# Landing loads issued from the ScalarE queue, and the two score tiles of a pair handled one step apart

## The diff under test

`land` and the wait in it move from SyncE to ScalarE: it is called at step u+6 of ScalarE's program, after the fills' evacuation and ahead of that step's exponential. And where `masked` and `exponentials` of an even tile and of the odd one behind it ran together in the even step, the odd one now runs at the start of the next step, ahead of that step's evacuation.

```diff
@@ -362,11 +362,6 @@
                 return [([x[:, p, CW - n : CW] for x in OT[1]], bank[:, 0:n]), ([x[:, p, S:SP] for x in OT[0]], bank[:, n : n + TAIL])]
             return [([x[:, p, COLS[h]] for x in OT[b % 2]], bank[:, 0 : CHUNK[h]])]
 
-        def weighed_before(eng, st, shift, p, s):
-
-            if p or st[1] + shift:
-                need2(eng, "o_mm", st, shift + p - 1, order_of((1 - p, half_of(s)), False) + 1)
-
         def out_bank_last(i):
             return SC[:, (2, 3, 0, 1, 2)[i], :]
 
@@ -377,11 +372,9 @@
         def bank(n):
             return SC[:, 2 + n % 2, :]
 
-        def together(n, turn):
-
-            if n >= UNITS or unit(n, turn)[1] % 2:
-                return []
-            return [n] if unit(n, turn)[1] == NS - 1 else [n, n + 1]
+        def second(n, turn):
+
+            return unit(n, turn)[1] % 2 == 1
 
         def keys_of(s):
 
@@ -703,15 +696,6 @@
                 for a in range(4):
                     sp_.dma_start(to[a], PX[nth % 4][a * 32 : (a + 1) * 32, 0 : 4 * w].rearrange("c (b x) -> c b x", b=4)).then_inc(px_out[nth % 4], 16)
 
-            def land(st, shift, k):
-
-                nth, (p, s) = nth_turned(st, shift, k), unit(TWOS[k][0], False)
-                sp_.wait_ge(px_out[nth % 4], 64 * (nth // 4 + 1))
-                weighed_before(sp_, st, shift, p, s)
-                to = landing(k)
-                blocks = 4 if s == NS - 1 else 8
-                sp_.dma_start(to.rearrange("p b j c -> p b (j c)"), pt_dram[nth % 20, :, 0 : blocks_of(k)].rearrange("p (b x) -> p b x", b=blocks)).then_inc(pt_in[nth % 4], 16)
-
             def batch(st, first=False, last=False, more=True):
                 if more:
                     need2(sp_, "ylo_g", st, 1, KT)
@@ -723,10 +707,6 @@
                     for k, shift in twos_at(n, 3, first, last):
                         if not (last and shift == 0):
                             write_turned(st, shift, k)
-
-                        j, of = (k - 1, shift) if k else (9, shift - 1)
-                        if (j, of) != (9, -1) if first else not (last and of == 0):
-                            land(st, of, j)
 
             for o in y_out:
                 sp_.wait_ge(o, 16 * (B + 3))
@@ -1017,6 +997,20 @@
                     ins = act.copy(to[0], x)
                 ins.then_inc(sems["othi_a"], 1)
 
+            def weighed_before(st, shift, p, s):
+
+                if p or st[1] + shift:
+                    need2(act, "o_mm", st, shift + p - 1, order_of((1 - p, half_of(s)), False) + 1)
+
+            def land(st, shift, k):
+
+                nth, (p, s) = nth_turned(st, shift, k), unit(TWOS[k][0], False)
+                act.wait_ge(px_out[nth % 4], 64 * (nth // 4 + 1))
+                weighed_before(st, shift, p, s)
+                to = landing(k)
+                blocks = 4 if s == NS - 1 else 8
+                act.dma_start(to.rearrange("p b j c -> p b (j c)"), pt_dram[nth % 20, :, 0 : blocks_of(k)].rearrange("p (b x) -> p b x", b=blocks)).then_inc(pt_in[nth % 4], 16)
+
             def gate_exp(st, shift):
                 need2(act, "gate_v", st, shift, 2)
                 act.activation(gate[:], gate[:], ACT.Exp).then_inc(sems["gexp_a"], 1)
@@ -1029,6 +1023,8 @@
 
             def batch(st, first=False, last=False):
                 for n in range(STEPS_LAST if last else UNITS):
+                    if n < UNITS and second(n, last):
+                        exponentials(st, n, last)
                     if fill_at(n - 1, st, first, last):
                         f, shift = fill_at(n - 1, st, first, last)
                         fill_hi(st, shift, f, bank(n - 1))
@@ -1040,10 +1036,13 @@
                         u, _ = lagging(n, T_LAG, True, last)
                         p, s = unit(u, last)
                         act.wait_ge(p_t, u + 1)
-                        weighed_before(act, st, 0, p, s)
+                        weighed_before(st, 0, p, s)
                         act.copy(kept(u, last), kept_from(u, last)).then_inc(pt_a, 1)
-                    for u in together(n, last):
-                        exponentials(st, u, last)
+                    for k, shift in twos_at(n, 6, first, last):
+                        if not (last and shift == 0):
+                            land(st, shift, k)
+                    if n < UNITS and not second(n, last):
+                        exponentials(st, n, last)
                     if n == 0 and first:
                         gate_exp(st, 0)
                     if n == GATES_AT[1] and not last:
@@ -1427,11 +1426,13 @@
 
             def batch(st, first=False, last=False):
                 for n in range(STEPS_LAST if last else UNITS):
+                    if n < UNITS and second(n, last):
+                        masked(st, n, first, last)
                     if fill_at(n - 1, st, first, last):
                         f, shift = fill_at(n - 1, st, first, last)
                         fill_lo(st, shift, f, bank(n - 1))
-                    for u in together(n, last):
-                        masked(st, u, first, last)
+                    if n < UNITS and not second(n, last):
+                        masked(st, n, first, last)
                     for w, shift in weighed(n - 1, first, last):
                         sums_lo(st, shift, w, last and shift == 0)
                     for k, shift in twos_at(n, 1, first, last):
```

## What the kernel has to compute

```python
# linear attention per head (softmax over q's columns and over k's rows), then
mu, var = mean(x), mean((x - mu) ** 2)
x = x + relu((x - mu) / sqrt(var + 1e-6) * g_ln @ w_ch1) @ w_ch2      # 512 -> 2048 -> 512
# then four causal heads as experts, the best two per token weighted by a gate
for e in range(4):                       # x is (8, 576, 512), head size 64
    q, k, v = x @ wq[e], x @ wk[e], x @ wv[e]
    a = softmax(causal(q @ k.T / 8))     # 576 x 576
    out += gate[e] * (a @ v @ wo[e])
```

## Where the time went without the edit

| | us |
|---|---|
| median of 3 (1241.59 to 1244.57) | 1242.39 |
| the profiled execution, its time / its span | 1244.57 / 1242.8 |
| PE busy in the span | 1210.0 (97%) |
| DVE busy | 674.3 (54%) |
| ACT busy | 381.0 (31%) |
| POOL busy | 227.0 (18%) |

### Its profile

How to read it: one execution, slowest core, us unless ns; L and a number is a source line. 1 busy time by engine, 2 the same in 40 slices (tenths; PEclk the granted TensorE clock), 3 DMA queues, 4 the chain that set the end, 5 groups by cost and what they waited for, 6 DMA issues and landing times.

```text
span 1242.8 us, 19269 instructions
## 1 busy us (share of the span) xinstructions
PE 1210.0 (97%) x7064; PEld 1007.5 (81%) x7064; DVE 674.3 (54%) x1713; ACT 381.0 (31%) x862; POOL 227.0 (18%) x252
## 2 busy tenths in 40 slices
PE   8999999999999999999999999999988999999998
PEld 7877888888888888888888888888877788887875
DVE  5786365365365365366356323321368776776662
ACT  4462131131131122121221201112244454455554
POOL 3533000000000000000000000002176465446221
PEclk9999999999999999999999999999999999999999
DMA  8741460370370270280270140160247777887652
GB/s 184 181 107 39 119 98 5 103 113 5 85 133 5 73 145 6 72 144 3 75 141 5 39 102 1 35 151 2 57 131 211 216 208 200 248 248 198 169 162 77
DMA packets 346320, 133.45 MB, mean 107 GB/s; under 512 B 242544, under 2 KB 330608, under 8 KB 346224
## 3 DMA queue, kind: packets, MB, share of 16 engines
q1 hardware_dynamic: 345696, 132.18, 44.4%
q10 hardware_dynamic: 528, 0.00, 0.0%
HBM read 72.49 MB, written 42.86 MB: 93 GB/s over the span
## 4 chain that ended last, share of the span: by engine, by line
PE 86%; DVE 5%; SPq 4%; DMA 2%; ACT 2%; issue 1%; POOL 0%; DVEq 0%; ACTq 0%
PE hb L1472 31%; PE yb L1560 31%; PE sc L1472 12%; PE ob L1718 4%; PE pa L1489 3%; SPq L704 2%; DMA pt<-turned 2%; PE pa L1480 1%; PE sc L1684 1%; PE tb L1684 1%; SPq L556 1%; DVE px L1401 1%; PE tb L1696 1%; DMA vsb<-in_v_dram 1%; ACT prob L1028 0%
## 5 line engine op out<-in xcount | busy, mean ns | idle before, releaser
L1273 DVE SCALAR_TENSOR_TENSOR hid_lo<-hb,hid_hi 128x512 fp32r<-128x512 f32 x144 | 99.5, 691 | 383.2 <-ACT hid_hi L917 383.2
L917 ACT ACTIVATE hid_hi<-hb 128x512 fp32r<-128x512 f32 x144 | 85.8, 597 | 614.7 <-PE hb L1472 614.7
L1560 PE MATMUL yb<-hid_hi,w_hi 128*128 128x512 f32 x576 | 226.6, 393 | 2.4 <-DVE hid_lo L1273 2.4
L1472 PE MATMUL hb<-xn_hi,w_hi 128*128 128x512 f32 (+1 forms) x580 | 228.2, 393 | 0.0
L1472 PE MATMUL hb<-xn_lo,w_hi 128*128 128x512 f32 (+1 forms) x580 | 225.3, 388 | 0.0
L1472 PE MATMUL hb<-xn_hi,w_lo 128*128 128x512 f32 (+1 forms) x580 | 225.2, 388 | 0.0
L1560 PE MATMUL yb<-hid_hi,w_lo 128*128 128x512 f32 x576 | 224.4, 390 | 0.0
L1560 PE MATMUL yb<-hid_lo,w_hi 128*128 128x512 f32 x576 | 224.1, 389 | 0.0
L1472 PEld LDWEIGHTS hb<-xn_hi,w_hi 128*128 128x128 f32 x580 | 108.9, 188 | 25.6 <-issue 2.2
L1560 PEld LDWEIGHTS yb<-hid_hi,w_hi 128*128 128x128 f32 x576 | 108.1, 188 | 24.9 <-issue 2.8
L1472 PEld LDWEIGHTS hb<-xn_hi,w_lo 128*128 128x128 f32 x580 | 109.0, 188 | 22.7
(11 more groups left out here) (216 smaller groups left out, 1819.7 us busy)
## 6 DMA issues: line engine op xcount, KB each, us to landing
qx<-in_q_dram SPq DMA_DIRECT2D x32, 288.0 KB, 5.5
ksb<-in_k_dram SPq DMA_DIRECT2D x8, 1024.0 KB, 5.8
vsb<-in_v_dram SPq DMA_DIRECT2D x32, 256.0 KB, 4.8
stage<-in_moe_w_ch_dram SPq DMA_DIRECT2D x16, 512.0 KB, 3.8
xn_lo<-ksb SPq DMA_DIRECT2D x128, 64.0 KB, 2.0
y_scratch<-ysb SPq DMA_DIRECT2D x32, 256.0 KB, 2.9
ysb<-xsb SPq DMA_DIRECT2D x128, 64.0 KB, 2.1
out_dram<-osb SPq DMA_DIRECT2D x32, 256.0 KB, 4.3
```

What stands on the lines that cost most here:

```text
L917: act.activation(HID[f % 2][0][:], hb[f % 2][:], ACT.Relu).then_inc(sems["hhi_a"], 1)
L1273: dve.scalar_tensor_tensor(out=lo[:], in0=hb[f % 2][:], scalar=0.0, in1=plain(hi[:]), op0=ALU.max, op1=ALU.subtract).then_inc(sems["hlo_v" ...
L1472: ins = pe.matmul(dst, l, r, start=(n == 0), stop=(n == len(terms) - 1))
L1560: ins = pe.matmul(yb[j][:], l, r, start=(f == 0 and m == 0 and not first), stop=(f == FT - 1 and m == 2), skip_group_check=True)
```

## Forecast, written ahead of the run

The prediction took TensorE to bound stage two and summed 1242.4 us before, less 5 for earlier landings, plus 1.5 for ScalarE's delay, to 1238.9 us, range 1232 to 1248.

## Measured

Change in run time: +0.91%.

The changed kernel takes 1253.78 us (median of 4, 1253.05 to 1255.27) against 1242.20 us before (1241.59 to 1244.57): a ratio of 1.0091, 95% interval 1.0074 to 1.0109. It is slower by 11.6 us. The execution that was profiled took 1249.75 us; it is the quickest of the changed kernel's five, and that of the kernel before (1244.57 us) is its slowest, so the two traces differ by 5.2 us, about half of the loss.

The account below looks back on a forecast made before the run.

Parts of the forecast that it names:

- What bounds stage two, and the ceiling: Stage two: TensorE bounds it; gain capped at 9.3 us of landed-weight waits and a little of 2.0 us behind ScalarE's evacuations.
- The landings start about 1 us earlier: Landing loads on ScalarE: start about 1 us earlier, each of six weight waits loses up to 1 us, about 5 us off.
- ScalarE's delay mostly absorbed, 1.5 us in all: ScalarE issuing loads and waiting for writes: 1 us delay for some groups, mostly absorbed, about 1.5 us back through late evacuations.
- The order on VectorE changes no work: VectorE's masks: reciprocal and transpose of single-tile groups come ahead of one mask, same work, nothing counted.
- The way to the other side: ScalarE's landing wait delays exponentials, VectorE and TensorE's banks, 0.3 us for each of some 65 landings: about 1251 us; slower given 0.25.

## Afterwards

### Why the prediction was wrong

**The cause of the outcome.** The change makes the kernel 11.6 us slower, 1253.8 instead of 1242.2 us, and both of its halves cost. Moving the landing loads to ScalarE, with nothing else changed, costs 4.2 us (ratio 1.0034). A kernel in which ScalarE only waits for those writes and issues nothing loses 3.5 us (1.0028), so the wait in ScalarE's in-order stream is enough for a loss of this size. Splitting the tile pair over two steps, with nothing else changed, costs 5.3 us (1.0043), and leaving the first of the eight batches unsplit brings that down to 1.6 us (1.0013): it is the odd tile coming late, above all where VectorE and ScalarE are the chain. The two ratios multiply to 1.0077 against 1.0091 (1.0074 to 1.0109) for the whole.

The prediction was 1238.9 us: 5 us off for earlier landings, 1.5 us on for ScalarE's delay, nothing for the new order on VectorE. For these three the runs show no gain, 3.5 us and 5.3 us lost.

**What bounds stage two, and the ceiling.** The claim was that TensorE bounds stage two (the eight batches of experts, 18 steps each) and that only the 9.3 us of waits for landed weights could be gained. This held for the later batches, where PE was busy for 39.46 of 40.7 us. It was taken from such a batch and used for all. In the stretch from 898 to 966 us, which holds the first batch, PE was busy for only 59.31 of 68 us before the change: of the chain that ended last, 22.7 us of this stretch are on VectorE and 6.4 us on ScalarE, against 26.5 us on TensorE, and the change acts there too. From the start of stage two to the last weighted products of the first batch it took 70.8 us before and 77.2 us after; the next six batches' 241.5 us became 243.6.

**The landings start about 1 us earlier: right, and it didn't help.** In one later batch, the landing was issued 4.0 us after its write's last issue before the change (1061.03 to 1065.05) and 3.2 us after it (1065.08 to 1068.31). PE's waits for the weights fell by 7.3 us, from 9.3 to 2.0; the prediction counted 5. But the waits for VectorE's low parts and maxima and for ScalarE's evacuations grew by more: all of PE's waits from 800 us on rose from 19.1 to 22.8 us. Nor does any run show the 5 us in its time: with the landings on ScalarE the kernel lost 4.2 us, and with the wait alone, where no landing comes earlier, 3.5 us.

**ScalarE's delay mostly absorbed, 1.5 us in all: mis-sized.** The prediction had 1 us for some groups. The trace has 31.4 us of ScalarE standing for writes in 17 waits, up to 3.5 us each, and 45.3 us with the landings moved alone. Most of it was absorbed, as predicted, in part because ScalarE had stood for TensorE's products at these places anyway. But ScalarE's busy share of a half did not make the rest free: the exponential or cast behind the wait is one that VectorE needs next, and TensorE after it. The wait alone, 3.5 us, is what the runs give for this term.

The Trainium skill (DMA: Bandwidth & Descriptors, Issuing engines are not separate DMA queues) says that issuing from another engine saves only the sequencer's time for the issue, since all run on the same DMA engines. The traces agree for the reads: the 384 KB landings took a median of 4.6 us from SyncE's queue and 4.5 us from ScalarE's. The writes did not all stay as they were. Those of 128 KB took a median of 2.5 us to land before, 3.9 us in the changed kernel and 3.4 us with the landings moved alone, but 2.7 us with ScalarE only waiting. Why, and what it adds to ScalarE's wait, no run isolates.

**"The order on VectorE changes no work: nothing counted."** This is the step that failed outright; the runs show 5.3 us in its place. The work is the same, but the order decided what overlaps. The gate arithmetic had run on VectorE while ScalarE took both exponentials; with the odd tile's mask behind it, VectorE did the gates first and then stood 1.25 us for ScalarE. With the odd tile moved further back, behind the bank evacuation, the kernel lost 8.3 us instead of 5.3.

**The way to the other side.** The prediction's strongest rival named the wait in ScalarE spreading to VectorE and the banks, with 1251 us. Its mechanism is right for about half of the outcome. Its time, 3 us short, is near by luck, since the other half is the split, which it didn't name; and its own sum does not give it: 0.3 us for each of 65 landings (the trace has 70) is 19.5 us, and less the 5 us of gain that is 1257 us. The range ended at 1248 and did not even hold the rival's time.

**The clock.** Over the four timed executions of the changed kernel the mean granted clock was 0.990, 0.995, 0.993 and 0.990, 0.992 in the mean, against 0.9954 in the mean of 42 executions of the kernel before. If TensorE were the limit all through, 0.0034 less of 1250 us would be 4 us; that is an estimate of a part of the 11.6 us, not one beside it, and no run isolates it. ScalarE's wait alone cost 3.5 us with a mean clock of 0.996, so the clock is not needed for that half. The Trainium skill (TensorE: Matmul & The Clock Gate, Terms) puts the penalty at the throttled time times the share of the clock that is held back, half of it at the lower level; by that rule the estimate is the same 4 us.

Within the profiled executions the clock moves time from one stretch to another. In the first batch it was 0.91 in the changed kernel and 0.98 before, and PE was busy 4.2 us longer for the same work; over the whole of both executions it was 0.995, since in the one before it was lower in the last batch (0.95 against 1.00). The clock does not decide the first batch by itself: at 0.91 too, the kernel with the odd tile behind the evacuation took 73.6 us for it and not 77.2, and at 0.95 the split took 75.2 us in all batches and 71.7 us where it spared the first.

**Open.** Between 1.0077 and 1.0091 the intervals leave nothing to explain, but they don't exclude 2 us from both halves meeting. How much of the landings' 4.2 us is the wait and how much the issuing on ScalarE and the later writes isn't parted. It wasn't tried which of VectorE's pieces between the two masks (gates, transposes, sums) costs most, nor a landing seven steps after the group's first unit, between the six of the change and the eight with which the kernel took 1332.29 us because the weights came too late.

### What to carry to other kernels

Before a wait is moved to an engine that others depend on, read what stands directly behind it in that engine's program and who waits for that; a busy share of half does not settle it. Read the ceiling and the bound per batch or stage, the first one above all, where pipelines fill and another engine is the chain. A reorder without new work can cost as much as new work: list what overlapped the moved piece, and what will now lie ahead of it.

### What the runs showed of the hardware

The window for a trip to DRAM and back is narrow. In the group that was followed the four writes, issued over 1.9 us, had landed about 3.2 us after the last issue, and the reads back took 2.8 us (128 KB) to 4.8 us (512 KB) in the median of the kernel before. With steps of about 2.3 us (40.7 us over 18), ScalarE stood up to 3.5 us for the write when it issued the read six steps after the first unit of its group. With the same read eight steps after it TensorE stood 77.5 us in 28 waits ahead of the products that use it, 42.9 us of them put to the landings, and the kernel was 7.2% slower.

The mean granted clock differed by up to 0.007 between executions of one and the same kernel on one chip (0.992 to 0.999 over 23 executions of the kernel before). The slower ones tended to have the lower clock: 0.992 at 1249.29 us and 0.996 at 1242.52 us with the landings alone on ScalarE. So one profile of a difference of this size can show half of it (5.2 of 11.6 us for the whole change) or none (1243.61 us with the landings alone, against 1244.57 us in the profile before).
